# Feeding TensorE at the start and in the last batches: an earlier score block, six weight buffers, and GpSimd for two subtractions

### What is the reference?

```python
scores = q_c @ k_c.T / sqrt(64)             # 4 x 8 heads x 9 chunks of 64x64
attn = exp(scores - max); attn /= (sum + 1e-9)
x = (attn @ v_c)                            # to [2304, 512]
h = x @ w_in1; x = (h * tanh(log1p(exp(h)))) @ w_out1       # 512 -> 2048 -> 512
h = x @ w_in2
g = where(h >= 1, h, where(h <= -1, 0, (h + 1)**2 / 4))
out = g @ w_out2                            # float32
```

### What does the change do?

Block 3's q and k are requested after the first scores instead of the third, and its scores come before the turning of block 1's probabilities instead of after it; VectorE's order in the prolog changes a little. Layer 1's weights get six raw buffers instead of three, at free places of the same tensor, and a table says which chunks are split at which step of tile 0. W_out pairs 0 and 1 are loaded as soon as the operand that lay in their buffer has been split. The low parts of W_out pairs 6 and 7 are computed by GpSimd, with a semaphore of their own that the batches and the loads of g for batches 4 and 5 wait for.

```diff
-RAW = 3
+RAW = 6
+RAW_AT = (0, 1024, 10112, 2048, 4352, 5376)
+SPLITS = ((3,), (4, 5), (6,), (), (7, 8), (9,), (), (10,), (11, 12), (13,), (), (14,), (15,))
...
-        w_raw = raw[:, 0:RAW * 2 * D].rearrange("p (j n) -> p j n", j=RAW)
+        w_raw = [raw[:, at:at + 2 * D] for at in RAW_AT]
...
         def load_w_out(p):
             if p < 2:
-                sp.wait_ge(xx_split, OPS * TWINS)
+                sp.wait_ge(xx_split, OPS * (TWINS - 1) + READY[("T3", "B22")[p]])
...
             elif b < 6:                                   # load_g
-                sp.wait_ge(wo_split, FPAIRS - 5 + b)
+                sp.wait_ge(wo_split_late, b - 3)
...
             load_weights(0)
             sp.dma_start(second.v, v_blocks[1]).then_inc(v_in_1, 16)
+            sp.wait_ge(s_done, 1)
+            load_q_k(SUB, home, q_k_in)
             load_weights(1)
             sp.dma_start(third.v, v_blocks[2]).then_inc(v_in_2, 16)
+            load_weights(2)
             sp.wait_ge(s_done, SUB)
-            load_weights(2)
-            load_block(SUB)
             load_weights(3)
-            j = W_AHEAD
+            sp.wait_ge(o_done, 1)
+            sp.dma_start(home.v, v_blocks[SUB]).then_inc(v_in, 16)
+            sp.wait_ge(o_done, SUB)
+            load_weights(4)
+            load_weights(5)
+            j = RAW
...
+                if n == LATE:
+                    load_w_out(0)
                 if n > 0:
                     store_gp(n - 1)
+                if n == LATE:
+                    load_w_out(1)
...
                 if n == LATE:
-                    load_w_out(0)
-                    load_w_out(1)
                     load_g(0)
...
-                    if t == 0:                            # out_part
+                    if t == 0 and q < 3:
                         pe.wait_ge(wo_split, 2 * q + j + 1)
+                    elif t == 0:
+                        pe.wait_ge(wo_split_late, j + 1)
...
             turn_probs(0, home)                           # TensorE's prolog
-            turn_probs(1, second)
             pe.wait_ge(q_k_in, 64)
             scores(fourth)
+            turn_probs(1, second)
             pe.wait_ge(v_in, 16)
             values(0, home)
...
-                    if first and s == 0:                  # ScalarE's tile
-                        split_weights(W_AHEAD - 1)
-                    if first and s + W_AHEAD < CHUNKS:
-                        split_weights(s + W_AHEAD)
+                    if first and s < len(SPLITS):
+                        for j in SPLITS[s]:
+                            split_weights(j)
...
-                rest_of_w_out(FPAIRS - 2)                 # VectorE's last_group
                 rest_of_g2(2)
                 make_gs(3)
-                rest_of_w_out(FPAIRS - 1)
                 rest_of_g2(3)
...
-                        rest_of_weights(W_AHEAD)          # VectorE's tile, s == 1
...
-                    if first and s > 0 and s + W_AHEAD < CHUNKS:
-                        rest_of_weights(s + W_AHEAD)
+                    if first and 0 < s < len(SPLITS):
+                        for j in SPLITS[s]:
+                            rest_of_weights(j)
...
             softmax_max(SUB, fourth)                      # VectorE's prolog
+            spread_turned(2, third)
             rest_of_first_weights(0, 0)
             rest_of_block(0, 0, 0, home)
-            spread_turned(2, third)
             rest_of_block(1, 0, 1, second)
+            rest_of_block(2, 0, 2, third)
             rest_of_first_weights(1, 0)
-            rest_of_block(2, 0, 2, third)
...
         def _(pool):
+            def rest_of_w_out(p):
+                pool.wait_ge(wo_hi_made, p + 1)
+                to_hi, to_lo = a_slot(p)
+                pool.tensor_tensor(to_lo, w_late[p % 2], to_hi.bitcast(F32), ALU.subtract).then_inc(wo_split_late, 1)
...
+            rest_of_w_out(FPAIRS - 2)
+            rest_of_w_out(FPAIRS - 1)
```

More of the change, by code:

```diff
@@ L131, in attention_then_two_ffns @@
                        gate_sb[:, 2 * D:3 * D], h_ps, 1)
-        third = place(w_raw[:, RAW - 1, 0:D], w_raw[:, RAW - 1, D:2 * D], gate_sb[:, 3 * D:4 * D],
+        third = place(w_raw[SUB][:, 0:D], w_raw[SUB][:, D:2 * D], gate_sb[:, 3 * D:4 * D],
                       gate_sb[:, 4 * D:5 * D], gate_sb[:, 5 * D:6 * D], ps[:, 4:6, :], 2)
@@ L287, in attention_then_two_ffns @@
         wo_split = sem("wo_split")
+        wo_split_late = sem("wo_split_late")
         g_in = [sem(f"g_in{i}") for i in range(5)]
@@ L304, in load_weights @@
                     sp.wait_ge(w_split, j - RAW + 1)
-                sp.dma_start(w_raw[:, j % RAW, 0:D], w1_in[j]).then_inc(raw_w[j % RAW], 16)
-                sp.dma_start(w_raw[:, j % RAW, D:2 * D], w1_out[j]).then_inc(raw_w[j % RAW], 16)
+                sp.dma_start(w_raw[j % RAW][:, 0:D], w1_in[j]).then_inc(raw_w[j % RAW], 16)
+                sp.dma_start(w_raw[j % RAW][:, D:2 * D], w1_out[j]).then_inc(raw_w[j % RAW], 16)
             def load_q_k(a, at, done):
@@ L842, in split_weights @@
                 act.wait_ge(raw_w[j % RAW], 32 * (j // RAW + 1))
-                act.copy(w_hi[:, j, :], w_raw[:, j % RAW, :]).then_inc(w_hi_made, 1)
+                act.copy(w_hi[:, j, :], w_raw[j % RAW]).then_inc(w_hi_made, 1)
             def empty_y(T):
@@ L1124, in rest_of_weights @@
                 dve.wait_ge(w_hi_made, j + 1)
-                dve.tensor_tensor(w_lo[:, j, :], w_raw[:, j % RAW, :], w_hi[:, j, :].bitcast(F32),
+                dve.tensor_tensor(w_lo[:, j, :], w_raw[j % RAW], w_hi[:, j, :].bitcast(F32),
                                   ALU.subtract).then_inc(w_split, 1)
@@ L1131, in rest_of_first_weights @@
                 dve.wait_ge(w_hi_made, j + 1)
-                dve.tensor_tensor(w_lo[:, j, cols], w_raw[:, j % RAW, cols], w_hi[:, j, cols].bitcast(F32),
+                dve.tensor_tensor(w_lo[:, j, cols], w_raw[j % RAW][:, cols], w_hi[:, j, cols].bitcast(F32),
                                   ALU.subtract).then_inc((w_first, w_split)[part], 1)
```

### Where does the old version spend its time?

The page is one execution under the profiler, slowest core; times in us unless marked ns, Lnnn a source line. Parts: engine busy times, 40 slices in busy tenths (PEclk is TensorE's granted clock), DMA queues, the critical chain, the costliest instruction groups (busy, mean ns, idle before and its releaser), DMA issues.

```text
span 814.7 us, 14605 instructions
## 1 busy us (share of the span) xinstructions
PE 796.4 (98%) x6094; PEld 786.6 (97%) x6094; DVE 552.0 (68%) x931; ACT 318.8 (39%) x402; POOL 0.7 (0%) x6
## 2 busy tenths in 40 slices
PE   7899999999999999999999999999899999999998
PEld 7899999999999999999999999999899999999998
DVE  6788557746665763664555668778587898777773
ACT  4544332312333221331334446447577543333331
POOL 0000000000000000000000000000000000000000
PEclk8999999999999999999999999999999999999999
DMA  6643253333325343344132252342766555444421
GB/s 220 192 150 113 65 179 127 136 110 111 136 84 190 116 137 110 110 151 186 49 132 91 97 188 103 140 171 98 264 238 208 169 175 156 130 130 130 130 79 52
DMA packets 74370, 113.16 MB, mean 139 GB/s; under 512 B 6208, under 2 KB 47168, under 8 KB 74304
## 3 DMA queue, kind: packets, MB, share of 16 engines
q1 hardware_dynamic: 73872, 111.44, 40.5%
q10 hardware_dynamic: 432, 0.79, 0.3%
HBM read 69.21 MB, written 42.99 MB: 138 GB/s over the span
## 4 chain that ended last, share of the span: by engine, by line
PE 86%; DVE 7%; DMA 3%; ACT 2%; issue 1%; SPq 0%; ACTq 0%; DVEq 0%
PE ps L597 8%; PE ps L598 7%; PE ps L599 7%; PE ps L578 7%; PE ps L580 7%; PE ps L579 7%; PE ps L631 7%; PE ps L633 7%; PE ps L634 7%; PE ps L718 6%; PE ps L720 6%; PE ps L719 6%; DMA raw<-k_blocks 1%; PE ps L539 1%; PE ps L507 1%
## 5 line engine op out<-in xcount | busy, mean ns | idle before, releaser
L857 ACT ACTIVATE raw<-ps 128x384 f32<-128x384 f32 x96 | 47.2, 492 | 261.0 <-PE ps L580 250.4
L597 PE MATMUL ps<-xg_hi,w_hi 128*128 128x384 f32 x384 | 130.2, 339 | 3.5 <-DVE xg_lo L1139 3.5
L598 PE MATMUL ps<-xg_lo,w_hi 128*128 128x384 f32 x384 | 128.3, 334 | 0.0
L599 PE MATMUL ps<-xg_hi,w_lo 128*128 128x384 f32 x384 | 128.3, 334 | 0.0
L578 PE MATMUL ps<-xg_hi,w_hi 128*128 128x384 f32 x380 | 127.0, 334 | 0.1
L580 PE MATMUL ps<-xg_hi,w_lo 128*128 128x384 f32 x380 | 127.0, 334 | 0.0
L579 PE MATMUL ps<-xg_lo,w_hi 128*128 128x384 f32 x380 | 126.9, 334 | 0.0
L718 PE MATMUL ps<-w_hi,xg_hi 128*128 128x256 f32 x334 | 94.8, 284 | 1.2 <-DVE xg_lo L1254 1.0
L719 PE MATMUL ps<-w_lo,xg_hi 128*128 128x256 f32 x334 | 94.5, 283 | 0.0
L720 PE MATMUL ps<-w_hi,xg_lo 128*128 128x256 f32 x334 | 94.5, 283 | 0.0
L1121 DVE CAST xg_hi<-raw 128x384 fp32r<-128x384 f32 x96 | 34.2, 357 | 76.9 <-PE ps L599 76.8
(11 more groups left out here) (107 smaller groups left out, 1497.1 us busy)
## 6 DMA issues: line engine op xcount, KB each, us to landing
g_scratch<-raw SPq DMA_DIRECT2D x48, 384.0 KB, 2.3
raw<-g_scratch SPq DMA_DIRECT2D x144, 128.0 KB, 2.5
sums<-raw SPq DMA_DIRECT2D x16, 896.0 KB, 5.1
raw<-sums SPq DMA_DIRECT2D x16, 896.0 KB, 4.8
raw<-w_in SPq DMA_DIRECT2D x24, 256.0 KB, 2.9
raw<-w_out SPq DMA_DIRECT2D x24, 256.0 KB, 3.7
raw<-q_blocks SPq DMA_DIRECT2D x18, 256.0 KB, 4.8
raw<-v_blocks SPq DMA_DIRECT2D x18, 256.0 KB, 3.0
```

What stands on the lines that cost most here:

```text
L597: pe.matmul(bank, wh, gh, start=(s == 0), stop=False)
L598: pe.matmul(bank, wh, gl, start=False, stop=False)
L599: mm = pe.matmul(bank, wl, gh, start=False, stop=(s == CHUNKS - 1))
```

### How long did it take before?

| what | value |
|---|---|
| median of the timed runs | 815.2 us |
| the profiled execution | 816.48 us, span 814.7 us |
| PE (matmul) busy | 796.4 us, 98% |
| DVE busy | 552.0 us, 68% |
| ACT busy | 318.8 us, 39% |
| POOL busy | 0.7 us, 6 instructions |

### What did the forecast say?

The prediction took TensorE to bound the kernel, busy 796.4 of 814.7 us. Its terms, 1.6 + 2.3 + 0.5 = 4.4 us, led from 815.2 to 810.8 us, range 808.5 to 813.8.

### Did it help?

Run time went down by 0.7%.

The changed kernel takes 809.72 us (median of eight runs, 809.47 to 811.41) against 816.05 us in its own comparison runs: a ratio of 0.993, 95% interval 0.9917 to 0.9942, or 6.3 us less. The profiled execution took 809.83 us, with a span of 808.0 us.

What follows compares the result with a forecast made beforehand.

Steps and rivals of the forecast that it cites:

- The earlier first product: Prolog: block 3's scores fill a TensorE gap, so block 2's turning and the first product come about 1.6 us earlier.
- about 7 us: Front of the kernel: TensorE's waits where the change acts, claimed as what can be won there, about 7 us.
- the second products' waits in tile 0: Tile 0: six buffers start weight transfers earlier and splits no longer pile up; 2.3 of 3.1 us expected back.
- The moved W_out load: W_out load that moves: claimed to feed no wait of TensorE, so 0 us.
- VectorE without two subtractions of 2.02 us: End of second layer: two subtractions leave VectorE, for which TensorE waited 1.0 us in the following batches; 0.5 us counted.
- GpSimd might be slow without cost: Late subtractions: GpSimd's results are needed only by batch 3, so it may be slower than VectorE at no cost.
- strongest way to a slower kernel: GpSimd's subtractions slow VectorE or hold g loads some 4 us each, front's gain lost: about 818 us; slower given 0.05.

### Why was the prediction right in the time and wrong in its terms?

The prediction was 4.4 us of gain, to 810.8 us in a range of 808.5 to 813.8 us, and 6.3 us were measured, 809.72 us against 816.05 us. The direction and the range held, but the time came from three parts of another size, one of them with the opposite sign. That the sum fell inside the range is luck: a gain that was counted as nothing and a loss that was counted as a gain were of nearly the same size. With only the front changed the kernel took 809.46 us, 7.2 us below the 816.67 us of the kernel before on its chip. With the earlier W_out load as well it took 803.41 us, 6.05 us less; in the traces the load accounts for 3.8 to 5.5 us in the last groups. With GpSimd's two subtractions added, which is the whole change, it takes 809.72 us, 6.3 us more. **The main cause of the gain is the front, 7.2 us by itself; the gain of the W_out load and the loss by GpSimd nearly cancel.** In the traces the front's lead is 7.5 us at the end of tile 0: 3.4 us by the earlier scores of block 3 and 4.1 us by the rest of the front.

1. *The earlier first product was forecast at 1.6 us.* The mechanism held and the size was off. With block 3's scores put back into the old order, the kernel took 813.18 us, 3.5 us more. The forecast counted block 3's scores (1.13 us) and 0.5 us of waiting for their k before them; TensorE had stood 0.95 us there. It left out the values of block 0 (0.85 us of the chain), which also stood behind that wait, ahead of the turning of block 2. It also left out the clock: between 10 and 20 us the mean granted clock was 0.70 before and is 1.00 after (before, behind a wait of 1.9 us that ended at 13.45 us, it was 0.50 from 15 to 20 us, the lower level of 1.2 GHz instead of 2.4), and the turning of block 2 took 1.80 us for 29 of its matmuls before and 1.15 us for all 32 after. The first product moved from 22.29 to 19.21 us, 3.1 us. (The forecast's "about 7 us" of waits at the front is not the sum of the three waits it named, which is 5.9 us; all of TensorE's waits in the first 75 us add up to 8.4 us.)

2. *Of the second products' waits in tile 0, 2.3 of 3.1 us were to come back, by the six buffers and the table of splits.* The mechanism held and the size was off again. All of these waits went: the second product's matmuls have no idle time left before them. At the end of tile 0 the lead is 7.5 us, 4.4 us more than at the first product. Waits make up 3.9 us of it: the 3.1 us, 0.4 us more of the same wait after 75 us, and 0.4 us of a weight load at 31 us. With block 3's scores in the old order but the buffers and the table as changed, tile 0 ended at 97.8 us, so this part of the front gives 4.1 us against the 101.9 us of before, with VectorE's new order in the prolog. The buffers, the table and that order were not tried one by one. The forecast held back 0.8 us without saying why. In the trace after, VectorE is busy for 9.7 of the 10 us between 30 and 40 us (8.1 before), but its work comes in time.

3. *The moved W_out load was to feed no wait of TensorE, for 0 us.* This step failed, by about as much as the front gave. With the load put back late the kernel took 815.11 us instead of 809.72. The wait was on the profile's page all along: the matmuls of the groups waited 3.6 us, once, for a copy by ScalarE. The forecast listed TensorE's waits in the first 75 us and from 640 us on, and this one is at 575 us; it is also put down to ScalarE's copy, not to a load. ScalarE had stood 3.87 us at the rounding of W_out's first pair, which waited for its transfer, and the copy for TensorE came behind it in ScalarE's program. Now the transfer starts at 559.30 us instead of 571.93 us, and the rounding no longer waits. In the trace before, the granted clock after the wait was 0.66 over 5 us; by estimate that is worth another 1.7 us (5 us times 0.34), and 3.6 + 1.7 = 5.3 us is close to the 5.5 us by which the two traces differ between the last tile of layer 1 and the first rounding of g. The fall of the clock did not come every time: in the trace with the load put back, TensorE waited 3.1 us, the clock behind it stayed at 1.00, and the stretch was 3.8 us longer than with the early load. Why it fell in one execution and not in the other stays open.

4. *VectorE without two subtractions of 2.02 us was to give 0.5 us, and GpSimd might be slow without cost.* The sign was wrong. With the two subtractions back on VectorE the kernel took 803.41 us, 6.3 us less than with GpSimd. GpSimd's two operations take 4.32 and 4.31 us, and in each the next sum of VectorE that has two operands in SBUF is held until it ends: that sum takes 3.83 and 4.28 us instead of 0.42. The two are held for 3.41 + 3.86 = 7.3 us, more than the 4.0 us that VectorE was spared. These sums head the chain to the batches' operands (sums, rounding by ScalarE, low part by VectorE), so TensorE's waits there went from 1.2 to 6.0 us, and the granted clock fell to 0.66 between 635 and 640 us (with VectorE doing the work it stays at 1.00): 4.8 us of waits and, by the same estimate, 1.7 us of clock are 6.5 us, against 6.3 measured. The waits are not for GpSimd's results: with each operation cut into seven pieces GpSimd took 5.91 us instead of 4.32, and the kernel took 806.25 us, 3.5 us less, since no sum then took over 0.96 us.

   The Trainium skill says in "SBUF — State Buffer", section "SBUF: two separate sides", that VectorE and GpSimd share a pair of SBUF ports under an exclusive lock, that whichever operation starts first keeps it for the whole instruction, and that a VectorE operation with two SBUF inputs needs it against a GpSimd operation that reads SBUF. The traces here agree: a sum of two SBUF operands was held for 3.4 and 3.9 us, and an addition with one operand in PSUM that began inside the same GpSimd operation took its usual 0.55 us.

5. *The forecast's strongest way to a slower kernel, about 818 us,* was GpSimd slowing VectorE by some 4 us an operation. That is what happened (3.4 and 3.9 us). It came with a front that gained more than forecast and with a W_out load that gained about 5 us, so the time did not end there. How the forecast got from two times 4 us to 818 us it did not say.

### What carries over to other kernels?

Before work is given to GpSimd, look at what VectorE runs at that time: here an operation with two SBUF operands was held until the GpSimd instruction ended, and the one addition with an operand in PSUM was not. So the place to try such help is a stretch where VectorE reads PSUM or has slack, and short instructions did less harm here than long ones. List TensorE's waits over the whole span, not only where the change is thought to act, and follow each through the engine that it is put down to: a copy that comes late may stand behind another instruction of its engine that waits for a load. When a change has several parts, compare the starts of a few marks in both traces: the lead at each mark shows the gain or loss of each stretch, which a sum of the whole hides.

### What did the runs show of the hardware?

- A subtraction of 1792 columns of fp32 took GpSimd 4.32 us and VectorE 2.02 us, so GpSimd 2.1 times as long; seven pieces of 256 columns, beside VectorE's sums, took GpSimd 5.91 us together, 0.84 us each.
- A VectorE sum that was held by GpSimd is counted as busy while it is held: 3.83 and 4.28 us in the profile for sums that take 0.42 us alone, and 3.3 us more busy time of VectorE in all.
- Beside those pieces VectorE's sums of 256 columns took 0.84 to 0.96 us instead of 0.42 us, with one exception of 0.50 us: about one piece each, as if the two engines took turns.
- After waits of TensorE of 3.6 us (before the change, until 579.4 us) and 3.8 us (after it, until 635.7 us) the mean granted clock was 0.66 between 580 and 585 us and between 635 and 640 us, so that each of these waits cost more than its own length. After a wait of 3.1 us at about 570 us (W_out loaded late) it stayed at 1.00.
